# Layer 2's up-projection by fifteen block products per unit instead of eighteen, with the down-projection in runs of nine groups

### What is the reference?

```python
# 4 sequences of 768 steps, 8 heads of 48: N = 3072 tokens, d_model = 384
cur = einsum('bhd,bhe->bhde', u * kt, vt); y[t] = rt @ (state + cur)
state = w * state + einsum('bhd,bhe->bhde', kt, vt)
x = attention_out                        # [3072, 384]
x = ((x @ w_a) * (x @ w_b)) @ w_out      # layer 1, d_ff = 1536
h = x @ w_in                             # layer 2, d_ff = 2048
out = (h * clip(h + 3, 0, 6) / 6) @ w_out2
```

### What does the change do?

Layer 2 now works on pairs of tiles and on five units of three blocks of d_ff, plus one single block (index 15). A unit is the product of a 3 x 3 arrangement of weight blocks with a 3 x 2 arrangement of inputs (three row blocks, two tiles). It is formed from 15 block products of sums of weight blocks with sums of input blocks. ScalarE copies seven partial results out of their banks and VectorE adds nine sums to get the six results a to f; the clip, the gate and the cuts follow. Five PSUM banks hold the partial results, so only three accumulate the down-projection. GpSimd forms and cuts the sums of weights during tiles 1 to 4 of layer 1 (32 steps named by `event_of`), and they are kept in DRAM; during layer 2 they are loaded in chunks of five forms (640 KB) into a ring of four. The fifteen input forms of a pair are summed by VectorE and cut by ScalarE (high) and GpSimd (low), before the first pair in tile 5 of layer 1, and otherwise during the late half of the pair before. Within a unit, TensorE runs the fifteen products without other work between them, and behind them the nine column groups (27 matmuls) of the down-projection of the unit before. The first unit of all has the last two down blocks of layer 1 behind its second product instead. GpSimd cuts the low parts of the early tile's gated values, VectorE those of the late tile. Layer 1's matmuls are the same in number.

```diff
+UNITS = 5
+FORMS = 15
+ROLES = "LRXYZ"
+P_ORDER = (1, 3, 9, 2, 14, 5, 4, 10, 7, 6, 12, 11, 8, 15, 13)
+AT_ORDER = {form: n for n, form in enumerate(P_ORDER)}
+BANK_OF = {3: "R", 10: "X", 9: "Y", 1: "L", 11: "Y", 5: "R", 2: "L", 12: "X", 14: "Z", 4: "L", 7: "R", 6: "L",
+           8: "R", 15: "Z", 13: "L"}
+OPENS = (1, 3, 9, 10, 15)
...
+SUMS = ("d part", "b part", "a part", "f", "a", "merge", "c", "b", "d")
+COPIES = ("S1", "S3", "S2", "S9", "S4", "S6", "S8")
+X_STEPS = (8, 4, 5, 10, 9, 11, 12, 1, 3, 2, 15, 14, 6, 13, 7)
...
-        def up2(pe, t, i):
...
+        def product2(pe, p, u, form):
+            role, at = BANK_OF[form], AT_ORDER[form]
+            n = PER_PAIR * p + 3 * u + at // CHUNK
+            if at % CHUNK == 0:
+                chunk_loaded(pe, n)
+            if u == 0:
+                pe.wait_ge(s_xlow, FORMS * p + X_AT[form] + 1)
+            if form == 1:
+                if u > 0:
+                    pe.wait_ge(s_mult2, outs(p, u - 1, "c"))
+                elif p > 0:
+                    pe.wait_ge(s_mult2, 2 * PER_PAIR * p)
+            elif form == 3:
+                if u > 0:
+                    pe.wait_ge(s_mult2, outs(p, u - 1, "a"))
+            elif form == 9:
+                if u > 0:
+                    pe.wait_ge(s_mult2, outs(p, u - 1, "e"))
+            elif form == 10:
+                if u > 0:
+                    pe.wait_ge(s_mult2, outs(p, u - 1, "d"))
+                elif p == 0:
+                    pe.wait_ge(s_g, TILES * N1)
+            elif form == 2:
+                pe.wait_ge(s_copy, copied(p, u, "S1"))
...
+            elif form == 8:
+                pe.wait_ge(s_sum, summed(p, u, "merge"))
+            elif form == 15:
+                pe.wait_ge(s_mult2, outs(p, u, "f"))
+            elif form == 13:
+                pe.wait_ge(s_copy, copied(p, u, "S8"))
+            passes(pe, unit_bank(p, u, role), ring[:, n % RINGS, at % CHUNK], x_form(form),
+                   first=form in OPENS).then_inc(s_prod2, 1)
...
+        def fill(pe, p, u, n):
+            b, j = divmod(n, KC)
+            if u > 0:
+                down2(pe, p, 3 * (u - 1) + b, (j,))
+            elif p > 0:
+                down2(pe, p - 1, 2 * PER_PAIR - 3 + b, (j,))
+            elif n < KC:
+                for z in (2 * n, 2 * n + 1):
+                    down1(pe, TILES - 1, N1 - LAG + z // KC, (z % KC,))
+        def unit2(pe, p, u):
+            product2(pe, p, u, 1)
+            product2(pe, p, u, 3)
+            if p == 0 and u == 0:
+                for n in range(KC):
+                    fill(pe, p, u, n)
+            product2(pe, p, u, 9)
+            product2(pe, p, u, 2)
+            product2(pe, p, u, 14)
+            product2(pe, p, u, 5)
+            product2(pe, p, u, 4)
+            product2(pe, p, u, 10)
+            product2(pe, p, u, 7)
+            product2(pe, p, u, 6)
+            product2(pe, p, u, 12)
+            product2(pe, p, u, 11)
+            product2(pe, p, u, 8)
+            product2(pe, p, u, 15)
+            product2(pe, p, u, 13)
+            if p > 0 or u > 0:
+                for n in range(3 * KC):
+                    fill(pe, p, u, n)
         def tensor_layer2(pe):
+            for p in range(PAIRS):
+                for u in range(UNITS):
+                    unit2(pe, p, u)
+                one, two = unit_bank(p, UNITS, "R"), unit_bank(p, UNITS, "L")
+                chunk_loaded(pe, PER_PAIR * p + PER_PAIR - 1)
+                pe.wait_ge(s_mult2, outs(p, UNITS - 1, "a"))
+                single2(pe, p, True, ((0, 5),), one)
+                down2(pe, p, 3 * (UNITS - 1))
+                pe.wait_ge(s_copy, (len(COPIES) * UNITS + 1) * (p + 1))
+                single2(pe, p, False, ((1, 11), (0, 10), (2, 8)), one)
+                single2(pe, p, False, ((2, 4), (3, 14)), two)
+                for i in range(3 * (UNITS - 1) + 1, PER_PAIR):
+                    down2(pe, p, i)
+                n = 2 * PER_PAIR - (3 if p + 1 < PAIRS else 2)
+                for i in range(PER_PAIR, n):
+                    down2(pe, p, i)
             for banks in (range(KC - 1), range(KC - 1, KC)):
-                for i in (N2 - 2, N2 - 1):
-                    down2(pe, TILES - 1, i, banks)
+                for i in (2 * PER_PAIR - 2, 2 * PER_PAIR - 1):
+                    down2(pe, PAIRS - 1, i, banks)
...
+        def load_chunk(sp, n):
+            if n >= RINGS:
+                sp.wait_ge(s_prod2, products_through(n - RINGS))
+            sp.dma_start(ring[:, n % RINGS, 0:m].bitcast(F32),
+                         in2_kept[c].rearrange("p (f z j) -> p f z j", f=CHUNK, z=2)[:, 0:m]).then_inc(s_ring[n % RINGS], 16)
...
+            for j in range(2):
+                sp.wait_ge(s_okept[j], 16 * PER_PAIR // 2)
+            sp.wait_ge(s_st, 16 * 2)
+            load_x_raw(sp, 0)
+            sp.wait_ge(s_y, CHUNKS)
+            sp.wait_ge(s_x_cut, B * TILES)
+            for q in range(12):
+                load_out2(sp, q, s_dg)
+            sp.wait_ge(s_ub, N1 * TILES)
+            for n in range(RINGS):
+                load_chunk(sp, n)
+            load_out2(sp, 12, s_dc)
+            load_chunk(sp, RINGS)
...
+        def prepare_in2(pool, e):
+            u, part = divmod(e, 3)
...
+            if e == PER_PAIR - 1:
+                plus(sums[0], w(0, 0), w(2, 0))
+                forms = [w(1, 0), w(0, 0), sums[0], w(2, 0)]
...
+        def sum_parts(dve, p, u):
+            l, r, x, y, z = (unit_bank(p, u, role) for role in ROLES)
+            dve.wait_ge(s_prod2, done2(p, u, 5))
+            dve.wait_ge(s_copy, copied(p, u, "S2"))
+            add_up(dve, held("d"), r, held("d"))
+            dve.wait_ge(s_prod2, done2(p, u, 10))
+            dve.wait_ge(s_copy, copied(p, u, "S9"))
+            add_up(dve, spare[:, 0], x, spare[:, 0])
+            dve.wait_ge(s_prod2, done2(p, u, 7))
+            add_up(dve, spare[:, 1], r, spare[:, 1])
+            dve.wait_ge(s_copy, copied(p, u, "S4"))
+            add_up(dve, z, z, held("f"))
+            dve.wait_ge(s_prod2, done2(p, u, 12))
+            dve.wait_ge(s_sum, summed(p, u, "a part"))
+            add_up(dve, x, x, spare[:, 1])
+            dve.wait_ge(s_copy, copied(p, u, "S6"))
+            add_up(dve, r, r, held("c"))
+            dve.wait_ge(s_prod2, done2(p, u, 11))
+            add_up(dve, y, y, held("c"))
+        def sum_b(dve, p, u):
+            r = unit_bank(p, u, "R")
+            dve.wait_ge(s_copy, copied(p, u, "S8"))
+            add_up(dve, r, r, spare[:, 0])
+        def sum_d(dve, p, u):
+            z = unit_bank(p, u, "Z")
+            dve.wait_ge(s_prod2, done2(p, u, 15))
+            add_up(dve, z, z, held("d"))
...
+        def gated(dve, p, u, o):
+            dve.wait_ge(s_act2, outs(p, u, o))
+            dve.scalar_tensor_tensor(out=out, in0=tm, scalar=1.0, in1=unit_bank(p, u, RESULT_IN[o]),
+                                     op0=ALU.min, op1=ALU.mult).then_inc(s_mult2, 1)
...
+        def x_low2(pool, p, n):
+            form = X_STEPS[n]
+            pool.wait_ge(s_xhigh, FORMS * p + n + 1)
+            nc.gpsimd.tensor_tensor(out=x_form(form)[:, LO], in0=x_buffer(form), in1=x_form(form)[:, HI].bitcast(F32),
+                                    op=ALU.subtract).then_inc(s_xlow, 1)
...
+        def low_early(pool, p, i):
+            k = 2 * PER_PAIR * p + i
+            o = EARLY_OUTS[i % 3] if i < 3 * UNITS else "a"
+            pool.wait_ge(s_high2, k + 1)
+            nc.gpsimd.tensor_tensor(out=g_slot(k)[:, LO], in0=held(o),
+                                    in1=g_slot(k)[:, HI].bitcast(F32), op=ALU.subtract).then_inc(s_low_early, 1)
...
+        def copy_s8(act, p, u):
+            act.wait_ge(s_prod2, done2(p, u, 8))
+            nc.scalar.activation(unit_bank(p, u, "L"), unit_bank(p, u, "R"), ACT.Copy).then_inc(s_copy, 1)
...
+        def unit_act2(act, p, u):
+            copy_s1(act, p, u)
+            copy_s3(act, p, u)
+            copy_s2(act, p, u)
+            copy_s9(act, p, u)
+            copy_s4(act, p, u)
+            copy_s6(act, p, u)
+            clipped(act, p, u, "f")
+            clipped(act, p, u, "a")
+            copy_s8(act, p, u)
+            clipped(act, p, u, "c")
+            high2(act, p, 3 * u)
+            clipped(act, p, u, "b")
+            high2(act, p, 3 * u + 1)
+            clipped(act, p, u, "e")
+            clipped(act, p, u, "d")
+            high2(act, p, 3 * u + 2)
 
         def scalar_layer2(act):
+            act.wait_ge(s_three, 2)
+            for p in range(PAIRS):
+                for u in range(UNITS):
+                    unit_act2(act, p, u)
+                    if u == 0:
+                        if p == 0:
+                            evacuate1(act, TILES - 1)
+                        else:
+                            evacuate2(act, 2 * p - 1)
+                copy_single(act, p)
+                for i in range(PER_PAIR + 5, 2 * PER_PAIR):
+                    high2(act, p, i)
```

(132 more changed lines are left out.)

496 lines of the change are left out of this document (366 added, 130 removed).

### What does the profiler show before the change?

How to read it: one execution, slowest core, us unless ns; L and a number is a source line. 1 busy time by engine, 2 the same in 40 slices (tenths; PEclk the granted TensorE clock), 3 DMA queues, 4 the chain that set the end, 5 groups by cost and what they waited for, 6 DMA issues and landing times.

```text
span 917.5 us, 15097 instructions
## 1 busy us (share of the span) xinstructions
PE 912.0 (99%) x6400; PEld 746.6 (81%) x6400; DVE 370.5 (40%) x607; ACT 329.6 (36%) x651; POOL 183.2 (20%) x159
## 2 busy tenths in 40 slices
PE   9999999999999999999999999999999999999998
PEld 6788888888888888888888888888888888888886
DVE  7746344525443344334222343343343343343332
ACT  6644323232333233242221343433433333333333
POOL 4976102111111111010755570000000000000000
PEclk9999999999999999999999999999999999999999
DMA  8653211121131121141311210100200100100000
GB/s 317 200 165 110 90 44 68 55 90 56 56 105 40 56 110 55 39 129 47 115 49 55 81 47 1 68 2 1 69 1 0 70 1 11 60 0 1 35 1 36
DMA packets 24425, 58.14 MB, mean 63 GB/s; under 512 B 2336, under 2 KB 8096, under 8 KB 24352
## 3 DMA queue, kind: packets, MB, share of 16 engines
q1 hardware_dynamic: 19952, 48.48, 15.8%
q10 hardware_dynamic: 4400, 8.65, 2.5%
HBM read 47.68 MB, written 9.44 MB: 62 GB/s over the span
## 4 chain that ended last, share of the span: by engine, by line
PE 98%; DVE 1%; ACT 0%; issue 0%; DVEq 0%; ACTq 0%
PE up_ps L695 32%; PE up_ps L772 21%; PE acc_ps L709 16%; PE acc_ps L786 11%; PE att_ps L786 11%; PE att_ps L587 2%; PE att_ps L650 1%; PE att_ps L655 1%; PE att_ps L619 1%; PE att_ps L636 1%; PE att_ps L644 1%; PE up_ps L729 1%; ACT A L827 0%; DVE first_rk L1017 0%; DVE first_A L1040 0%
## 5 line engine op out<-in xcount | busy, mean ns | idle before, releaser
L695 PE MATMUL up_ps<-x_cut,w_up 128*128 128x512 f32 x1296 | 307.2, 391 | 0.2 <-ACT x_cut L840 0.2
L695 PEld LDWEIGHTS up_ps<-x_cut,w_up 128*128 128x128 f32 x1296 | 241.7, 188 | 52.9 <-issue 3.0
L899 ACT ACTIVATE g_cut<-tmp 128x512 fp32r<-128x512 f32 x168 | 106.2, 632 | 214.6 <-DVE tmp L1122 141.8
L1130 DVE SCALAR_TENSOR_TENSOR g_cut<-tmp,g_cut 128x512 fp32r<-128x512 f32 x168 | 125.5, 747 | 117.5 <-ACT g_cut L899 117.5
L709 PE MATMUL acc_ps<-g_cut,w_down 128*128 128x512 f32 x648 | 157.3, 390 | 0.0
L709 PEld LDWEIGHTS acc_ps<-g_cut,w_down 128*128 128x128 f32 x648 | 121.2, 188 | 26.0 <-issue 0.6
L1124 DVE SCALAR_TENSOR_TENSOR tmp<-tmp,up_ps 128x512 f32<-128x512 f32 x96 | 66.1, 688 | 182.9 <-ACT tmp L893 182.9
L893 ACT ACTIVATE tmp<-up_ps,three 128x512 f32<-128x512 f32 x96 | 66.2, 690 | 171.0 <-PE up_ps L772 171.0
L1122 DVE TENSOR_TENSOR tmp<-tmp,up_ps 128x512 f32<-128x512 f32 x72 | 49.5, 688 | 169.5 <-PE up_ps L695 169.5
L772 PE MATMUL up_ps<-x_cut,w_up 128*128 128x512 f32 x432 | 105.7, 389 | 0.0
L772 PE MATMUL up_ps<-x_cut,w_in_first 128*128 128x512 f32 x432 | 105.4, 389 | 0.0
(11 more groups left out here) (107 smaller groups left out, 557.3 us busy)
## 6 DMA issues: line engine op xcount, KB each, us to landing
nat<-in_natural SPq DMA_DIRECT2D x20, 704.0 KB, 6.0
rkT<-in_rk_turned SPq DMA_DIRECT2D x20, 512.0 KB, 3.8
w_raw<-in_moe_w_out SPq DMA_DIRECT2D x28, 192.0 KB, 2.4
layer_out_T<-stage ACTq DMA_DIRECT2D x6, 768.0 KB, 3.4
x_cut<-layer_out_T SPq DMA_DIRECT2D x6, 768.0 KB, 4.3
outT<-stage ACTq DMA_DIRECT2D x5, 768.0 KB, 3.3
w_raw<-in_moe_w_in SPq DMA_DIRECT2D x12, 256.0 KB, 4.3
first_rk<-in_rk_turned SPq DMA_DIRECT2D x4, 512.0 KB, 5.9
```

The costliest lines, as they stand in the source:

```text
L695: mm = pe.matmul(up_ps[:, m, :], w_up[i // PB][:, a, m, c, cols], x_cut[:, t % 2, b, c, :], start=(z == 0), stop=(z == len(order) - 1))
L899: nc.scalar.activation(g_cut[:, n % GR, HI, :], tmp[:, n % 2, :], ACT.Copy, scale=1.0 if n < TILES * N1 else 1.0 / 6.0).then_inc(s_gh, 1)
L1130: dve.scalar_tensor_tensor(out=lo, in0=tmp[:, n % 2, :], scalar=1.0 if n < TILES * N1 else 1.0 / 6.0, in1=hi.bitcast(F32), op0=ALU.mult, o ...
```

### How fast was the old version?

| what | value |
|---|---|
| median of 3 runs | 919.77 us |
| the profiled execution, by its own time | not listed apart; the runs gave 918.85, 919.77 and 919.86 us |
| its span | 917.5 us |
| PE busy | 912.0 us (99%), 6400 matmuls in the records |
| DVE busy | 370.5 us (40%), 607 instructions |
| ACT busy | 329.6 us (36%), 651 instructions |
| POOL busy | 183.2 us (20%), 159 instructions |
| DMA moved | 58.14 MB, 63 GB/s in the mean |
| chain that ended last | PE 98%, DVE 1% |

### What was expected?

TensorE was taken to bound layer 2, with no idle time. From 919.8 us, less 30.6 saved, plus 30 of unit waits and 2 + 2 + 2 + 1 of smaller terms: about 926 us, range 912 to 938.

### Did it help?

Change in run time: +3.7%.

The changed kernel takes 953.92 us, the median of 4 runs (952.15 to 955.13), against 919.82 us before (918.85 to 919.88), run beside it. The ratio is 1.0374, with a 95% interval of 1.036 to 1.0389. It is 34 us slower, where 926 us (912 to 938) was predicted. The profiled execution is the slowest of the four, 955.13 us; it spans 953.2 us, 35.7 more than before. The changed kernel's executions lie 3 us apart, the earlier kernel's 1 us, so a difference of 3 us between variants is near the scatter.

The account below looks back on a forecast made before the run.

Parts of the forecast that it names:

- The saving: Layer 2's block products: three of 18 removed in each of 15 units, 135 matmuls at 0.227 us, 30.6 us less.
- The waits within a unit: Layer 2's units: TensorE waits before forms 8 and 15 for VectorE's sums, 2.0 us a unit, 30 us in all.
- the restart: After each wait in a unit: a matmul shows its 389 ns latency instead of 227, 0.16 us more.
- The changes of pair: At two pair changes: GpSimd's 15 cuts of 1.14 us hold back the late cuts, 1 us or so each.
- Layer 1: Layer 1's attention: GpSimd's weight sums may cost it 1 us.
- The first ring chunk: Start of layer 2: chunk loads only after layer 1's last up-projection, with one down block to cover it, 2 us.
- The first two units: Start of layer 2: no down groups stand between these two units, 2 us.
- The strongest way to the other side: Layer 2's units: VectorE's sums under 0.69 us, waits 18 us in all, kernel near 914 us; chance of faster 0.27.

Follow-up runs that it names:

- all five repairs: Changed kernel with VectorE's low cuts at pair changes, merge and gate f first, first chunk stored earlier, layer 1's down blocks first, w_in steps spread: 902.43 us.

### Why was the prediction wrong?

The change made the kernel 34 us slower (953.9 us against 919.8). It saves 30.6 us of matmuls and brings 66 us of new losses of TensorE. The main cause is the preparation of the next pair's input forms, on VectorE, GpSimd and ScalarE at once: it costs 13.7 and 15.1 us at the ends of the first two pairs of tiles, and with either VectorE's or GpSimd's part of it left out the kernel took some 27 us less. Forecast was 926 us, slower by 6: the side was right, the size was not.

- **The saving, 30.6 us: right.** 135 matmuls fewer at the 0.2267 us from start to start. All matmuls of layer 2 are on the path, since before the change nothing else ended later.
- **The waits within a unit, 30 us forecast: right in place, too large.** The forecast read them from VectorE's chain of 0.69 us operations: form 8 waits for the sum merge, form 15 for gate f. Both are there, at 1.50 us a unit, 22.5 in all. From start to start the first costs 0.87 us, as forecast (0.9); the second costs 0.50 and not 0.7, since sum c and gate f follow in steps of 0.60 us and not 0.72. The forecast then added 0.16 us to each for the restart, 0.32 in all, though a wait counted to the next product's start already has it in; the trace shows 0.12 more, once. With merge and gate f moved ahead of sum a in VectorE's order, and copy S8 ahead of a clip in ScalarE's, the kernel took 941.7 us, 12.3 less, so more than half of it was the order and not the amount of work.
- **The changes of pair, 2 us forecast, 28.8 measured: the step that failed.** The forecast took GpSimd's fifteen cuts at 1.14 us each, the mean of a row of mixed shapes (a cut of this shape takes 1.29), and gave 1 us a change for the late cuts that they hold back. VectorE's twelve sums and sixteen late cuts stand in no term of it, and nothing was put down for what the engines do to each other. In the trace an operation of VectorE with both inputs in SBUF takes 1.12 to 1.28 us in the mean beside GpSimd's cuts, and 0.69 when these are left out, so the two engines' work adds up: 28 operations of 0.69 and 15 of 1.3, 39 us, have to go into the some 30 us of the late half. That the two contend there, the Trainium skill says in "SBUF — State Buffer", section "Who interferes with whom"; the forecast didn't use it. And ScalarE's queue held each late high cut behind up to three input forms that waited for the other two engines. Without VectorE's sums the kernel took 926.3 us, without GpSimd's cuts 926.9. Spreading the forms over the late blocks alone brought 941.8, 12.1 less; with the same spreading and the fifteen cuts moved to VectorE, which adds work to it, 928.2 us, another 13.6 less. That divides the loss about evenly between the queue's order and the two engines' turns, in this order of the edits.
- **The clock: not in the forecast.** After the gaps at the changes of pair the granted clock fell from 2.4 to 1.2 GHz, for some 10 us in all at the first change (means of 0.83, 0.82 and 0.76 over 10, 10 and 7 us), and nine matmuls took up to 3.72 us in place of 2.20. The gaps themselves sum to 7.8 us at the first change (0.96, 2.71, 2.38 and 1.77), out of 13.7. Of the rest, 5.9 us, the groups of matmuls behind the last three gaps hold 5.1, by which they are longer than at the full clock; no run tried the clock by itself. In the kernels without the gaps the granted clock there is 1.00.
- **Layer 1, 1 us forecast, 9.2 measured.** GpSimd's weight steps stand two to a period in tiles 1 and 2 and fill it: GpSimd is busy 78% of the time from 200 to 300 us, and 19.2 of the 20 us around the second gap. The attention's products in the same queue come late, VectorE waits for them up to 6.1 us, and TensorE stands 3.04 and 3.23 us. With the same steps spread over tiles 1 to 3 the kernel took 945.1 us, the same as with the steps' work left out. The two gaps are 6.3 of the 9.2 us; a stretch of slow clock behind the second is part of the rest, and 1.0 us stayed with the work left out and is not explained. The forecast's 1 us was not worked out from the periods in which the steps stand. The layer's loss also varies: in the executions of the variants that don't touch it the second gap was 2.8 to 5.3 us.
- **The first ring chunk, 2 us: right** (1.95). **The first two units, 2 us forecast: 3.7**, since ScalarE's three copies of layer 1's last sums stand ahead of copy S1 of the second unit. Running layer 1's last blocks and copies first took 3.1 us off both.

The strongest way to the other side, shorter sums of VectorE and only 1.2 us a unit, had the right direction for that term (1.50), but not its reason: a sum takes 0.69 us, and only the next one starts after 0.60. The other terms covered it. With all five repairs the same fifteen products take 902.4 us, 17 us less than before the change.

### What carries over to other kernels?

Before work is put on an engine off the path, put it beside what the engine has in that stretch, not in the span. For VectorE and GpSimd, add their times where both read SBUF and VectorE's operations have both inputs there. An engine's queue passes its waits on: work for the next stage, put in front of work for this one, makes TensorE wait for everything that the former waits for, so pace it at one item per block. Where a chain of small sums gates TensorE, do first what TensorE asks for first.

### What did the runs show of the hardware?

VectorE's operation on two SBUF operands of 128x512 float32 takes 0.69 us alone and up to 1.79 us when it starts during one of GpSimd's (1.29 us alone, up to 1.75 beside VectorE). Operations of VectorE with one operand in PSUM kept to 0.69 us beside GpSimd's cuts within the units. Gaps of TensorE of 1 to 3 us, four in 20 us, were followed by stretches at 1.2 GHz. A single gap of some 3 us was followed by one in some executions and not in others: in the changed kernel's trace nine matmuls took 2.35 us behind a gap of 3.04 us and 3.04 us behind the next, of 3.23; in the kernel with the forms spread out the first gap was 3.04 us again, with 3.91 us behind it, and the second 2.98, with 2.34. So this part of the cost differs from one execution to the next. With gaps of 0.71 and 0.22 us in every ordinary unit the granted clock stayed at 1.00.
